# Eight of sixteen MLP output steps placed among the next attention's first tiles, and one pair's rotation moved to GpSimd

### What is the reference?

```python
q_rot, k_rot = rotate(q), rotate(k)          # x1*cos - x2*sin, x1*sin + x2*cos
scores = scale * q_rot @ k_rot.T
attn = exp(scores - max(scores)); attn = attn / (sum(attn) + 1e-9)
x = (attn @ v) -> (B, S, H*D)
h = maximum(x @ w_in, 0)                     # 512 -> 1024
conv_out = depthwise 3-tap convolution of h along the sequence
y = (h * sigmoid(conv_out)) @ w_out          # 1024 -> 512
```

### Which lines change?

- The steps of the MLP's output no longer follow at a fixed lag. Steps 0 to 7 follow hidden tiles 5, 7, 8, 10, 11, 12, 13 and 14. Steps 8 to 11 run whole after the first four score tiles of the next attention, and steps 12 to 15 in halves after the next eight; before, step 12 ran whole after the first tile and steps 13 to 15 in halves after the next six. In the last batch, steps 8 to 15 follow the last hidden tile.
- The ring of u_hi and u_lo grows from 6 to 9 units, and y_sb gets memory of its own; the copy of y's first half moves from unit 13 to unit 15, that of the second half from score tile 7 to score tile 12 of the next attention.
- For batches 1 to 3 VectorE rotates slots 0 to 5 only. Slots 6 and 7 (the last pair) go into buffers of their own, and GpSimd multiplies and adds them after its normalisation of tiles 1, 3, 5, 9, 11 and 13 of that batch's own attention.

```diff
--- before.py
+++ after.py
@@ -30,16 +30,18 @@
     TILES = 2 * FULL + 1
     HALO = HALF + 2
     UNITS = 2 * NF
-    LAG = 5
-    UR = LAG + 1
+    UR = 9
     EPS = 1e-9
     AHEAD = FULL + 2
     NB = S // 32
     BEHIND = 4
     GAP = 2
+    MLP_HEADS = 6
     EARLY = 4
     FIRST_D, LAST_D = range(ND // 2), range(ND // 2, ND)
-    LATE = [[(UNITS - LAG + 1, range(ND))]] + [[(n, ds)] for n in range(UNITS - LAG + 2, UNITS) for ds in (FIRST_D, LAST_D)]
+    STEPS_AFTER = [5, 7, 8, 10, 11, 12, 13, 14]
+    LATE = [[(n, range(ND))] for n in range(NF, NF + 4)]
+    LATE += [[(n, ds)] for n in range(NF + 4, UNITS) for ds in (FIRST_D, LAST_D)]
     CHUNKS = [(0, 2), (2, 4), (4, 6), (6, 8), (8, 10), (10, 13), (13, 16), (16, NB)]
 
     ctx = ExitStack()
@@ -73,6 +75,8 @@
 
 
         x_all = sb("x_all", [128, S], F32)
+        y_sb = sb("y_sb", [128, ND, HALF], F32)
+        c_late, w_late = sb("c_late", [128, S], F32), sb("w_late", [128, S], F32)
         with ExitStack() as attention:
             turned = sb("turned", [128, 2 * TILES, S], F32, attention)
             P = sb("P", [128, AHEAD, S], F32, attention)
@@ -81,8 +85,8 @@
         xs = sb("xs", [128, 2, S], F32, mlp)
         conv = sb("conv", [128, 2, HALF], F32, mlp)
         u = sb("u", [128, 2, HALF], F32, mlp)
+        sb("between", [128, 3, S], F32, mlp)
         u_hi, u_lo = sb("u_hi", [128, UR, HALF], F32R, mlp), sb("u_lo", [128, UR, HALF], F32R, mlp)
-        y_sb = sb("y_sb", [128, ND, HALF], F32, mlp)
 
 
         banks = ctx.enter_context(nc.psum_tensor("banks", [128, 8, 512], F32))
@@ -100,6 +104,7 @@
         sin_done, sin_first = sem("sin_done"), sem("sin_first")
         cos_done = sem("cos_done")
         rotated = sem("rotated")
+        late_in, late_products = sem("late_in"), sem("late_products")
         swapped = [sem(f"swapped_{pair}") for pair in range(PAIRS)]
         scores = sem("scores")
         maxima = sem("maxima")
@@ -122,7 +127,6 @@
         GROUPS = [(0, 2), (2, FULL), (FULL, FULL + 1), (5, 7), (7, 9)]
         N_GROUPS = PAIRS * len(GROUPS)
         N_TABLES, N_CONSTS = 16, 16
-        LOAD_DMA = 32 * PAIRS
 
         def head_rows(n):
 
@@ -162,7 +166,11 @@
 
             if isinstance(g, int) and g == 0:
                 return (qk_in if j % 4 < 2 else qk_more_in)[j % 2], 32 * (j // 4 + 1)
-            return qk_in[j % 2], g * LOAD_DMA - LOAD_DMA // 2 + 32 * (j // 2 + 1)
+            return qk_in[j % 2], 32 * PAIRS // 2 + (g - 1) * 16 * MLP_HEADS + 32 * (j // 2 + 1)
+
+        def products_before(g):
+
+            return H + (g - 1) * MLP_HEADS if g else 0
 
         def rope_buffers(j, starting):
 
@@ -196,6 +204,7 @@
         OUT_LOW_AT = [0, 1, 3, 5]
         ROTATED_AT = [9, 11, 13, 15]
         SINES_AT = [4, 6, 8, 10]
+        LATE_AT = [1, 3, 5, 9, 11, 13]
 
         def values_at(pair, chunk):
             return min(TILES * (pair + 1) + BEHIND + chunk, N_SCORES - 1)
@@ -249,21 +258,29 @@
                 sp.wait_ge(y_copied, 2 * b + half + 1)
                 sp.dma_start(y_out[b, :, :, half * HALF:(half + 1) * HALF], y_sb[:, :, :]).then_inc(y_stored, 16)
 
+            def load_late(b, j):
+                sp.dma_start(c_late[:, :], qk[b, j, :, :]).then_inc(late_in, 16)
+                sp.dma_start(w_late[:, :], qk_swapped[b, j, :, :]).then_inc(late_in, 16)
+
             def prepare(b):
                 for j in range(2):
                     load_qk(b, j, False)
-                for j in range(1, H + 1):
+                for j in range(1, MLP_HEADS + 1):
                     sp.wait_ge(rotated, b * H + j)
-                    if j + 1 < H:
+                    if j + 1 < MLP_HEADS:
                         load_qk(b, j + 1, False)
                     swap_heads(b, j - 1)
+                    if j == 4:
+                        load_v(b, 0)
+                    if j == 5:
+                        load_late(b, MLP_HEADS)
                     if j == 6:
-                        store_y(b - 1, 0)
-                    if j == H - 1:
-                        load_v(b, 0)
-                    if j == H:
                         values_read(b - 1, 3)
                         load_v(b, 1)
+                        store_y(b - 1, 0)
+                sp.wait_ge(rotated, b * H + MLP_HEADS + 1)
+                load_late(b, MLP_HEADS + 1)
+                swap_heads(b, MLP_HEADS)
 
             def prepare_first():
                 for j in range(4):
@@ -301,6 +318,8 @@
                 values_read(b, 2)
                 prepare(b + 1)
                 store_y(b, 1)
+                sp.wait_ge(rotated, (b + 2) * H)
+                swap_heads(b + 1, H - 1)
 
             for b in range(B - 1):
                 batch(b, False)
@@ -409,13 +428,12 @@
                 pe.wait_ge(x_split, b * PAIRS + PAIRS)
                 for n in range(UNITS):
                     hidden_tile(b, n, range(KD) if n >= EARLY else range(KD - 1, KD))
-                    if n >= LAG:
-                        output_step(b, n - LAG)
+                    if n in STEPS_AFTER:
+                        output_step(b, STEPS_AFTER.index(n))
                 if last:
-                    for n in range(UNITS - LAG, UNITS):
+                    for n in range(NF, UNITS):
                         output_step(b, n)
                     return
-                output_step(b, UNITS - LAG)
                 for t, tile in enumerate(FIRST_TILES):
                     if t < 2:
                         pe.wait_ge(gated, b * UNITS + (UNITS - 2 if t == 0 else UNITS))
@@ -540,7 +558,7 @@
 
             def gated_mlp(b, last):
                 for n in range(UNITS + 2):
-                    if n == NF + LAG:
+                    if n == STEPS_AFTER[-1] + 1:
                         copy_y(b, 0)
                     if n < UNITS:
                         relu(b, n)
@@ -577,11 +595,11 @@
         def _(dve):
             def rope_add(g, j, starting=False):
                 c, w = rope_buffers(j, starting)
-                dve.wait_ge(cos_done, g * H + (j + 1))
+                dve.wait_ge(cos_done, products_before(g) + (j + 1))
                 if starting and j < 2:
                     dve.wait_ge(sin_first, j + 1)
                 else:
-                    dve.wait_ge(sin_done, g * H + (j + 1) - 2)
+                    dve.wait_ge(sin_done, products_before(g) + (j + 1) - 2)
                 nc.vector.tensor_tensor(R[:, j, :], c, w, ALU.add).then_inc(rotated, 1)
 
             def times_cos(g, j, starting=False):
@@ -629,10 +647,8 @@
                     dve.wait_ge(pv_done, b * PAIRS + pair - 1)
                 if b > 0 and t == FULL + 1:
                     dve.wait_ge(u_split, b * UNITS)
-                if b > 0 and t == FULL + 2:
+                if b > 0 and t == TILES:
                     dve.wait_ge(y_step, b * UNITS)
-                if b > 0 and t == TILES + 3:
-                    dve.wait_ge(y_stored, 2 * b * 16)
                 nc.vector.transpose(turned[:, turned_slot(pair, i), :], p_tile(pair, i)).then_inc(turned_done, 1)
 
             def x_low_last(b):
@@ -687,9 +703,9 @@
                         apply_gate(b, n - 1)
                     if n < UNITS:
                         tap(b, n, 2, tap1, tap2)
-                    if not last and n % 2 == 0 and 2 <= n <= 2 * (H - GAP):
+                    if not last and n % 2 == 0 and 2 <= n <= 2 * (MLP_HEADS - GAP):
                         rope_add(b + 1, GAP + n // 2 - 1)
-                    if not last and n % 2 == 1 and n // 2 < H - GAP:
+                    if not last and n % 2 == 1 and n // 2 < MLP_HEADS - GAP:
                         times_cos(b + 1, GAP + n // 2)
                         times_sin(b + 1, GAP + n // 2)
                 if not last:
@@ -766,11 +782,27 @@
                 pool.wait_ge(w_hi_done, 2 * n + 1 if h < H // 2 else H)
                 nc.gpsimd.tensor_tensor(lo, raw, hi.bitcast(F32), ALU.subtract).then_inc(w_split, 1)
 
+            def late_cos(b, j):
+                pool.wait_ge(late_in, (b - 1) * 64 + 32 * (j - MLP_HEADS + 1))
+                alone(pool)
+                nc.gpsimd.tensor_tensor(c_late[:, :], c_late[:, :], cos_t[:, :], ALU.mult).then_inc(late_products, 1)
+
+            def late_sin(b, j):
+                nc.gpsimd.tensor_tensor(w_late[:, :], w_late[:, :], sin_t[:, :], ALU.mult).then_inc(late_products, 1)
+
+            def late_add(b, j):
+                pool.wait_ge(late_products, (b - 1) * 4 + 2 * (j - MLP_HEADS + 1))
+                alone(pool)
+                nc.gpsimd.tensor_tensor(R[:, j, :], c_late[:, :], w_late[:, :], ALU.add).then_inc(rotated, 1)
+
             def attention(b, first):
                 for pair in range(PAIRS):
                     for k, (a, e) in enumerate(GROUPS):
                         for i in range(a, e):
                             normalise(b, pair, i)
+                            if b > 0 and tiles_before(pair, i) in LATE_AT:
+                                at = LATE_AT.index(tiles_before(pair, i))
```

(1 more changed line is left out.)

### What did one profiled run look like?

One profiled execution on the slowest core, in us unless ns is written; L12 is line 12 of the kernel. 1 busy time (PEld: TensorE's weight loads), 2 busy tenths in 40 slices (PEclk: granted clock), 3 DMA queues, 4 the chain that ended last, 5 costly groups with the idle time before them and its releaser, 6 DMA issues.

```text
span 507.0 us, 16115 instructions
## 1 busy us (share of the span) xinstructions
PE 448.3 (88%) x6834; PEld 342.1 (67%) x6834; DVE 382.8 (76%) x744; ACT 255.9 (50%) x621; POOL 204.4 (40%) x238
## 2 busy tenths in 40 slices
PE   7788798779998999969999899979999799979996
PEld 5334455669984455859996355769996355769995
DVE  3799888989848899759756899769856899816440
ACT  1243757155555466246554566335464565527451
POOL 1264676645324455403232446604224355703221
PEclk9796889999999699999999799999999799999999
DMA  7896302345471022436280122254461111200011
GB/s 256 273 360 213 121 12 90 131 144 170 125 226 48 2 97 96 126 113 201 81 269 12 48 96 80 89 167 146 136 213 67 48 55 58 83 4 1 0 49 47
DMA packets 21656, 57.73 MB, mean 114 GB/s; under 512 B 2640, under 2 KB 6736, under 8 KB 19280
## 3 DMA queue, kind: packets, MB, share of 16 engines
q1 hardware_dynamic: 21584, 56.71, 34.3%
HBM read 42.55 MB, written 4.72 MB: 93 GB/s over the span
## 4 chain that ended last, share of the span: by engine, by line
PE 59%; DVE 26%; issue 8%; ACT 3%; DMA 2%; POOL 1%; SPq 0%; DVEq 0%; POOLq 0%; ACTq 0%
PE banks L346 12%; DVE turned L636 10%; PE banks L324 9%; DVE neg_max L605 8%; PE banks L380 7%; PE banks L381 7%; PE banks L382 7%; PE banks L362 6%; PE banks L364 5%; PE banks L363 5%; DVE conv L648 2%; DVE c_start L590 1%; DVE recip L615 1%; DVE R L585 1%; DMA w_start<-qk_swapped_dram 1%
## 5 line engine op out<-in xcount | busy, mean ns | idle before, releaser
L470 ACT ACTIVATE P<-banks,neg_max 128x576 f32<-128x576 f32 x144 | 106.6, 740 | 120.8 <-DVE neg_max L605 120.5
L751 POOL TENSOR_SCALAR P<-P,recip 128x576 f32<-128x576 f32 x144 | 105.8, 746 | 128.8 <-DVE recip L622 128.4
L324 PE MATMUL banks<-R 64*128 64x288 f32 (+1 forms) x320 | 118.7, 496 | 20.0 <-ACT P L470 17.3
L605 DVE TENSOR_REDUCE neg_max<-banks 128x1 f32<-128x576 f32 x144 | 106.4, 739 | 28.3 <-PE banks L324 28.0
L346 PE MATMUL banks<-turned,V 32*64 32x128 f32 (+1 forms) x4608 | 109.3, 303 | 17.8 <-DVE turned L636 9.7
L324 PE MATMUL banks<-RX 64*128 64x288 f32 (+1 forms) x320 | 118.8, 497 | 0.7 <-ACT P L470 0.5
L346 PEld LDWEIGHTS banks<-turned,V 32*64 32x64 f32 x4608 | 79.2, 136 | 58.1 <-issue 40.4
L755 POOL TENSOR_TENSOR u_lo<-u,u_hi 128x288 fp32r<-128x288 f32 x64 | 55.5, 871 | 153.2 <-ACT u_hi L516 153.2
L636 DVE STREAM_TRANSPOSE turned<-P 128x576 f32<-128x576 f32 x144 | 109.5, 762 | 4.1 <-POOL P L751 4.1
L648 DVE SCALAR_TENSOR_TENSOR conv<-banks,taps,conv 128x288 f32<-128x288 f32 x128 | 65.4, 513 | 47.0 <-ACT conv L505 46.9
L362 PE MATMUL banks<-x_hi,wi_hi 128*128 128x290 f32 x256 | 77.8, 304 | 11.1 <-DVE u L656 9.6
(11 more groups left out here) (36 smaller groups left out, 517.9 us busy)
## 6 DMA issues: line engine op xcount, KB each, us to landing
V<-v_rows_dram SPq DMA_DIRECT2D x16, 1152.0 KB, 6.3
RX<-R SPq DMA_DIRECT2D x64, 144.0 KB, 3.7
xc<-qk_dram SPq DMA_DIRECT2D x24, 288.0 KB, 2.9
xs<-qk_swapped_dram SPq DMA_DIRECT2D x24, 288.0 KB, 3.5
y_dram<-y_sb SPq DMA_DIRECT2D x8, 576.0 KB, 3.6
c_start<-qk_dram SPq DMA_DIRECT2D x8, 288.0 KB, 5.8
w_start<-qk_swapped_dram SPq DMA_DIRECT2D x8, 288.0 KB, 6.4
wi_raw<-w_in_dram SPq DMA_DIRECT2D x1, 2048.0 KB, 11.7
```

The costliest lines, as they stand in the source:

```text
L324: last = nc.tensor.matmul(out, x[rows, q, qc], x[rows, k, cols], start=True, stop=True)
L470: nc.scalar.activation(dst, src, ACT.Exp, bias=neg_max[:, c:c + 1], scale=1.0, accum_out=row_sum[:, c:c + 1]).then_inc(exps, 1)
L605: nc.vector.tensor_reduce(out=neg_max[:, c:c + 1], in_=banks[:, 2 * (t % 2):2 * (t % 2) + 2, 0:HALF], axis=AX.XY, op=ALU.max, negate=True) ...
L751: nc.gpsimd.tensor_scalar(p, p, recip[:, c:c + 1], 1.0, ALU.mult, ALU.mult).then_inc(normed, 1)
```

### How long did it take before?

| | before |
|---|---|
| median of 3 runs | 514.37 us (513.0 to 516.76) |
| the profiled execution's own time | 508.85 us |
| its span in the trace | 507.0 us |
| TensorE busy | 448.3 us (88%) |
| VectorE busy | 382.8 us (76%) |
| ScalarE busy | 255.9 us (50%) |
| GpSimd busy | 204.4 us (40%) |
| chain that ended last | PE 59%, DVE 26%, issue 8% |

### What did the forecast say?

TensorE was taken to bound the MLP's end, VectorE the attention tiles once the steps are over. Savings of 6.0 us a transition less the losses left net 0.7 to 1 us, some 2.5 us in all: 512 us, range 504 to 518.

### What happened to the run time?

Faster: a run takes 0.62% less time than it did.

| | before | after |
|---|---|---|
| median | 513.05 us (507.06 to 516.76, 20 runs) | 508.76 us (505.82 to 513.45, 20 runs) |
| ratio to before | | 0.9938, 95% interval 0.9914 to 0.9962 |
| the profiled execution's own time | 508.85 us | 511.33 us |
| span in the trace | 507.0 us | 509.5 us |

The changed kernel is 0.6% faster: 3.2 us by the ratio, 4.3 us between the two medians. Each ratio in this document leaves out the runs of either kernel that took over 1.5% longer than its fastest, and so can differ from the ratio of the medians beside it. The two profiled executions stand the other way round: that of before was 4.2 us under its kernel's median, that of after 2.6 us over its own. So the whole spans are not compared here, only stretches, each with its granted clock.

A forecast was written before the change was run, and what follows sets the result against it.

The forecast's parts named there:

- The MLP's side: End of the gated MLP: four output steps of 1.5 us leave, 6.0 us saved at each of three transitions, before new waits.
- new TensorE waits: Units 6 and 9 without an output step, and the second score tile: an estimated 1.7 us lost.
- The attention's side: Attention's first twelve tiles: tiles 1 to 3 cost 2.25 us more, tiles 7 to 11 cost 1.05 us more.
- The rotation on GpSimd: GpSimd's six products and sums delay normalisation, 0.3 us lost; taking the rotation off VectorE in the MLP buys little.
- The later copy of y: Copy moved from tile 7 to tile 12, just before the first P.V matmuls needing its banks: about 1.1 us lost.
- The low clock: Stretch of low granted clock at 285 to 290 us may vanish: about 1.1 us back.
- its way to a slower kernel: GpSimd's insertions and later copy each stall VectorE 1 us more, low clock moves later: 519 us; slower by over 1%: 0.16.
- the 1.28 us of x_lo: Time assumed for each of GpSimd's six products and sums in the attention, going by its x_lo: about 1.28 us.

### Why was the prediction right, and which of its terms were off?

The prediction was 512 us from 514.37, a gain of 2.4 us; 3.2 us were measured (ratio 0.9938, interval 0.9914 to 0.9962), and a second timing gave 0.9913 (0.9877 to 0.995). Direction and size were right, but several of its terms were off and cancelled in part, so that the size is partly luck. Batches are counted from 0; a gate is VectorE's last step of an MLP unit, a maximum its first of a score tile.

**The main cause.** The output steps taken out of the TensorE-bound MLP shorten it by more than they cost among the next attention's tiles. The stretch from the first to the last gate of a batch fell from 39.69 to 36.50 us (37.19 in the next batch), that from the last gate to the attention's second maximum from 3.57 to 1.32 us: 5.4 us less in the first of these. From the second to the thirteenth maximum it takes 20.82 instead of 17.36 us, 3.45 us more. So 2.0 us remain at this transition before what tiles 12 to 20 take back. Counted in the same way the three transitions won 1.1, 2.0 and 1.3 us, and 1.1, 1.4 and 1.1 us in a second trace of the changed kernel. It is the steps and not the rotation that gain: with the rotation alone moved the kernel was no faster (ratio 1.0075), and with the rotation left on VectorE, the steps moved and the copy of y put ahead of one exponential it took 499.76 us, ratio 0.9718 (0.9667 to 0.977).

**The MLP's side was forecast too small.** A step was priced at 1.5 us and four of them at 6.0 us, less 1.7 us of new TensorE waits, 4.3 us in all. Both terms were off. A step takes 1.59 us (257.90 to 259.49), since the 40 matmuls counted in 5.00 us include some that only reach into that window: 6.4 us for four. Of the waits only one came, 0.85 us ahead of the second score tile, and none at the two units without an output step. That gives 5.5 us; 5.4 us were measured where the clock stayed full, but 4.8 us in the next batch and 4.9 and 4.6 us in a second trace, where the mean granted clock from first to last gate was 0.95, and 4.0 us in batch 0. Between the last gate and the first maximum no wait of VectorE is left (261.62 + 0.46, then 262.00 us).

**The attention's side was right.** 3.3 us were forecast (three tiles with a whole step instead of a half, five slowed from VectorE's 1.47 to TensorE's 1.68 us), 3.45 measured in two transitions and 2.95 in the first. TensorE was busy for 20.78 of the 20.82 us.

**The rotation on GpSimd buys nothing in the MLP and costs more than forecast.** That TensorE bounds the MLP there held: with the steps moved but the rotation left on VectorE, first to last gate took 36.51 us against 36.50. With the rotation alone moved the kernel was slower, ratio 1.0075 (1.0024 to 1.0125; 1.003 by the medians of all runs). The forecast cost of 0.3 us a transition was 0.75 to 1.22: with all else equal, tiles 12 to 20 took 13.21, 13.21 and 13.68 us with the rotation on GpSimd and 12.46 us without, at full clock. What was overlooked is that VectorE itself can be stopped by a GpSimd instruction that it doesn't wait for: its addition of epsilon over 128x2 elements took 0.74 us instead of 0.15 and ended at 176.69 us, with GpSimd's sum (176.67 us). All 35 such additions over 0.2 us in the seven traces started inside a GpSimd instruction and ended within 0.04 us of its end. The kernel before had shown it already, with 1.24 us for one at 72.93 us.

The Trainium skill, "SBUF — State Buffer", section "Who interferes with whom", states that VectorE in a 2-port mode and GpSimd take one port pair by turns, each for a whole instruction, and that `tensor_scalar` can enter such a mode while `tensor_reduce` can't; "VectorE: DVE Perf Modes", section "Mode 2×_2P", asks for source and destination in SBUF and for an outermost dimension above one that is even, or odd and equal in both. By that rule, the trace agrees: the 128x2 addition was held up. The 128x1 addition at 172.75 us, with one element per partition, took its usual 0.13 us in the middle of a GpSimd product (172.43 to 173.85 us).

**The later copy of y cost what was forecast, 1.1 us, and more through the clock.** With the copy ahead of tile 12's exponential, the distance between the maxima of tiles 13 and 14 fell from 2.69 to 1.67 us, TensorE's wait before its first P.V matmuls from 2.08 to 1.05 us, tiles 12 to 20 of batch 1 from 14.26 to 13.21 us, and the kernel took 503.21 us, ratio 0.9885 (0.9822 to 0.9948).

**The low clock was forecast to vanish, and came back later.** This is the step that failed. What the forecast built on did happen: past the second score tile TensorE is fed without gaps up to tile 12, and from the second to the thirteenth maximum its mean granted clock rose from 0.91 (0.87 in the first transition) to 1.00. But then it waits 2 us for the copy, which wasn't counted against the clock. Before the change, tiles 12 to 20 ran at a mean granted clock of 0.80, 0.86 and 0.86 in the three transitions; after it at 1.00, 0.89 and 0.79, and in a second trace at 0.79, 0.89 and 0.89. With the steps moved, the rotation left on VectorE and the copy late, it was 0.89 in two of three. So it was low in seven of nine stretches with the late copy. In the two traces with the copy ahead of tile 12's exponential it was full in all six. The late copy's wait comes ahead of the low clock here, though not every such wait was followed by one. One short stretch of it costs about 1.0 us (15.21 against 14.26 us) to 1.5 us (14.94 against 13.49 us), and 2.2 us in one transition (16.49 us). The forecast had copy and clock cancel; in fact tiles 12 to 20 took 14.26 to 16.49 us where 13.34 to 14.12 us stood before. That the low clock merely moves later had stood in the prediction as part of its way to a slower kernel. What could be had back was near the forecast of 1.1 us: tiles 12 to 14 took 4.18 us at a clock of 0.55 before the change, and 3.30 us at full clock with the steps moved and the copy early.

**A second stretch of low clock had no term.** In the trace of the kernel before, the clock was full from the first to the last gate of all four batches. In the two traces of the changed kernel it was 0.95 or 0.96 there in five of eight, and first to last gate then took 37.08 to 37.37 us instead of 36.50 in batches 1 and 2. What brings it is not shown.

**What stays open.** The two profiled spans differ by +2.5 us, the medians by -4.3 us, so no pair of traces adds up to the measured ratio. Over all three transitions, tiles 12 to 20 took 46.0 us after the change (46.3 in the second trace) and 40.8 before, which is more than the 4.4 us (3.6 us) won ahead of them. The one trace of the kernel before was 4.2 us quicker than that kernel's median, at a mean granted clock of 0.953. In 40 other timed runs of that kernel, on two chips, the median of that clock was 0.943; in 32 of the changed kernel it was 0.957. Runs at 0.950 to 0.954 had a median span of 509.5 us before (9 runs) and 508.2 us after (7 runs). So a good part of the gain goes with less time at the low clock. Some of that is the change's own doing, as tiles 1 to 12 show, but where the low clock fell in the timed runs isn't known.

Where the changed kernel's clock was full, the stretches give 5.4 - 3.45 = 2.0 us less, and 14.26 - 13.34 = 0.9 us more against before's better batches: 1.1 us a transition, 3.3 us in three. The agreement with 3.2 us rests on that choice of undisturbed stretches, and is luck as far as these traces go. Nor is it known what the rotation on GpSimd costs in all. Beside the 0.75 us or more a transition that the stretches show, taking it back changed the ratio from 0.9885 to 0.9718 with the early copy, but from 0.9938 or 0.9913 to 0.9978 (0.9924 to 1.0032) without it. By the medians of all runs these are 0.983 and 0.974, and 0.992 or 0.993 and 0.995.

### What carries over to other kernels?

Matmuls moved from a stage that TensorE bounds into one that VectorE bounds are worth only the slack that they find there: here at most 5.4 us a transition were freed and 3.45 us given back, because the first twelve tiles became TensorE-bound. Look at what waits behind the last moved step: the copy that frees its PSUM banks moved with it. Putting that copy ahead of one exponential took the ratio from 0.9938 to 0.9885, with intervals that overlap, and with the rotation on VectorE from 0.9978 to 0.9718, with intervals that don't. And before handing small work to an idle GpSimd, look for short VectorE instructions that can't run beside it.

### What was not expected of the hardware?

- A VectorE `tensor_scalar` over 128x2 elements, 0.15 us alone, took 0.74 and 0.65 us while a GpSimd `tensor_tensor` of 128x576 (1.42 us) ran, and ended within 0.04 us of it. A GpSimd `tensor_scalar` of 128x576 (0.74 to 0.76 us) held it as well, for 0.50 to 0.76 us. Transposes (0.76 to 0.78 us), maxima from PSUM (0.72 to 0.76 us) and the 128x1 forms of the addition and the reciprocal (0.13 and 0.16 us) that ran beside GpSimd were not stretched.
- The same GpSimd product took 1.40 to 1.45 us, 0.15 us more than the 1.28 us of x_lo that had stood in for it.
- The time of one kernel ranged from 505.8 to 513.5 us in 20 runs, more than the change itself is worth, and its two profiled executions differed most where the granted clock did: tiles 12 to 20 of batch 1 took 14.26 us at 1.00 and 16.28 us at 0.79.
